# The first tile's x: half of it by selection products instead of transfers, and three steps moved behind the first MLP units

## The chip, the cores and the metric

The kernel runs on one core of a Trainium2 chip. Its metric is the device time of one execution in microseconds, the median over several executions. A core has TensorE (matrix products, into eight PSUM banks), VectorE, ScalarE and GpSimd (elementwise work), and SyncE (SP), which here only issues transfers.

## The reference, cut

Attention with a delta rule over 768 steps, for 4 batches of 8 heads, then two MLPs on 3072 tokens.

```python
k_n = k / (norm(k) + 1e-6)                       # B, H, S, D = 4, 8, 768, 48
for t in range(S):
    y[:, :, t] = q[:, :, t] @ state
    v_old = state^T k_n[t]
    state = state + beta[t] * outer(k_n[t], v[t] - v_old)
x = y.transpose(0, 2, 1, 3).reshape(3072, 384)
x = ((x @ w_a) * (x @ w_b)) @ w_out              # d_ff 1536
h = x @ w_in                                     # d_ff 2048
out = (max(h, 0) + alpha * min(h, 0)) @ w_out2
```

## The kernel before, in words

The steps of a sequence are cut into 12 chunks of 64, and two chunks form a pair. For a pair the kernel makes gram products of k and q, solves a triangular system on VectorE (the "solver", steps `IN`, `ROW`, `XT`), and then walks a chain per chunk: `H1` to `H4` give the corrected values u, `HY` the chunk's y, `HS` the new state. One pair gives one tile of 512 tokens (128 steps of 4 batches) to the MLPs. There are 6 tiles.

The MLPs work on x transposed, as `x_hi` and `x_lo`: three parts (`kc`) of 128 features by 512 tokens, each split into a rounded half and its remainder, so that a product is made of three fast ones (L508, L509, L510). One tile has 68 units: `A` and `BB` (x by w_a and w_b, nine products of 512 columns), `O`, then `H` and `Y` for the second MLP. The order of everything is written out by hand in one list, `seq`, and each engine walks through that list and picks its own steps. While the MLP units of one tile run, the pair after it is worked on beside them (`beside`), so only the first pair stands alone at the front.

`HY` leaves y in `y_sb` with the features of a head on the lines of one half, in an order of its own. To become x, ten pieces (`x_parts`) must be put on other partitions of `x_raw`. Before the change transfers do all of it (`x_rows`, L392): the first chunk's from SP's queue in step `("XL", 0, 0, T)`, the second chunk's from the queues of SP, ScalarE and GpSimd at once in `("XL", 0, T, P)`. Step `XS` then rounds `x_raw` into `x_hi` on ScalarE (L946) and subtracts on VectorE into `x_lo` (L1221), one part at a time, and `A` waits for `xl_ok` ahead of each part.

Steps `F` (L639) are filler products of ones, which nothing reads: they keep TensorE at work while it waits. In the second chunk's chain there were three behind each of six steps and ten more at its end.

Around the front's end stand some steps for the second pair: `KI` 1 (the inverse norms, and beta by them, four small VectorE instructions), `GM` 2 and `GM` 3 (the gram products by beta, one VectorE instruction of 1024 columns each, L1106), `HE` 1 (the state after the second chunk, L1211 and L1216). `DG` (L912, ScalarE) copies the diagonal blocks of the grams into `dgc` for the second solver; it waits for `GM`. `dgc` is also written for the first solver, which reads it once at its start (L1004).

```python
for c, kinds in enumerate((("H2", "H3", "H4", "HS", "HY"), ("H1", "H2", "H3", "H4", "HY", "HS"))):
    for kind in kinds:
        seq += [(kind, c)] + [("F", 0, 1)] * (3 * (c > 0 or kind not in ("HS", "HY"))) + beside0.get((c, kind), [])
seq += [("XL", 0, T, P), ("LV", 2), ("LV", 3), ("WT", 2)] + [("F", 0, 1)] * 10 + [("XS", 0, kc) for kc in range(KC)] + [("HE", 1), ("GM", 3)]
```

Of the kernel before, what the change touches and what calls it, by code (L numbers as in the profile page):

```python
# [5 lines left out]
ALU = mybir.AluOpType  # L6
ACT = mybir.ActivationFunctionType
AX = mybir.AxisListType
F32 = mybir.dt.float32
F32R = mybir.dt.float32r  # L10

P = 128


def build(nc, q, k, v, beta, wa, wb, wo, win, wout, alpha, out):
# [31 lines left out]
    with ctx:  # L47
        def sb(name, shape, dt=F32, stack=ctx):
            return stack.enter_context(nc.sbuf_tensor(name, shape, dt))
# [10 lines left out]
        spare, kn_bank, b0_bank = (bank[0], bank[2]), bank[3], bank[5]  # L60

        ident = sb("ident", [P, P])

# [50 lines left out]
        pt1 = [sb(f"pt1_{i}", [P, UH, T]) for i in range(2)]  # L114
        dgc = sb("dgc", [P, SB, SB])
        blk = sb("blk", [P, SB, SB])
        inv = sb("inv", [P, SB, SB])
# [37 lines left out]

        x0_ld, xp_ld = [sem(f"x0_ld{kc}") for kc in range(KC)], [sem(f"xp_ld{kc}") for kc in range(KC)]
        e_ok, f_ok, g_ok, gh_ok, gl_ok = (sem(n) for n in ("e_ok", "f_ok", "g_ok", "gh_ok", "gl_ok"))
# [92 lines left out]
        for n in range(1, ROWS + 1):  # L250
# [4 lines left out]
        beside0 = {(0, "H2"): [("PT", 0, 1, 1)], (0, "H3"): [("KS", 2), ("SQ", 3)], (0, "HY"): [("XL", 0, 0, T)], (1, "H1"): [("PT", 1, 0, 0), ("WS", 0)], (1, "H2"): [("PT", 1, 1, 0), ("WS", 1)],  # L255
                   (1, "H3"): [("PT", 1, 1, 1), ("WS", 2)], (1, "H4"): [("KS", 3), ("KN", 1), ("WS", 3), ("WT", 0), ("WT", 1)],
                   (1, "HY"): [("KI", 1), ("GM", 2)]}
        for c, kinds in enumerate((("H2", "H3", "H4", "HS", "HY"), ("H1", "H2", "H3", "H4", "HY", "HS"))):
            for kind in kinds:
                seq += [(kind, c)] + [("F", 0, 1)] * (3 * (c > 0 or kind not in ("HS", "HY"))) + beside0.get((c, kind), [])  # L260
        seq += [("XL", 0, T, P), ("LV", 2), ("LV", 3), ("WT", 2)] + [("F", 0, 1)] * 10 + [("XS", 0, kc) for kc in range(KC)] + [("HE", 1), ("GM", 3)]

# [15 lines left out]
        def beside(p):  # L278
# [3 lines left out]
            if p > 1:  # L282
                for n, g in enumerate(TR_ORDER):
                    at[(0, 1, 2, 4)[n // 2]].append(("TR", p, g))
                for g in range(2):
                    at[3 + 4 * g].append(("GG", 2 * p, g))
                    at[5 + 4 * g].append(("GG", 2 * p + 1, g))
            else:

                at[35].append(("PM", 2))  # L290
                at[46].append(("PM", 3))
# [93 lines left out]

        X_SP, X_ACT, X_POOL = (0, 3, 7), (1, 4, 9), (2, 5, 6, 8)
        XP = [[sum(1 for n, x in enumerate(x_parts()) if x[2] == kc and (n in X_POOL) == gp) for kc in range(KC)] for gp in range(2)]

        def x_rows(queue, p, lo, hi, some, loaded):
            yv = y_sb[:].rearrange("p (b u) s -> p b u s", b=B)  # L390
            for h, e, kc, row, n in [list(x_parts())[m] for m in some]:
                queue.dma_start(x_raw[row:row + n, kc].rearrange("p (b s) -> p b s", b=B)[:, :, lo:hi],  # L392
                                yv[T * y_half(h) + e:T * y_half(h) + e + n, :, h // 2, lo:hi]
                                ).then_inc(loaded[kc] if lo else loaded, 16)

# [28 lines left out]
        def _(sp):  # L424
            for st in seq:
# [51 lines left out]
                elif kind == "WT":  # L477
                    n = st[1]
                    sp.wait_ge(lo_ok, n + 1)
                    sp.dma_start(split[n], w_two[:, n % RG].bitcast(F32).rearrange("p i c -> p (i c)")).then_inc(w_st[n % RG], 16)  # L480
                elif kind == "XL":
                    _, p, lo, hi = st
                    if p == 0:
                        sp.wait_ge(y0_free, 4 if lo else 2)
                        if lo:
                            x_rows(sp, p, lo, hi, X_SP, x0_ld)
                            continue
                    else:
                        for b in range(2):
                            sp.wait_ge(*is_free(b, "HY", 2 * p + 1))  # L490

                        sp.wait_ge(unit_ok, NU * (p - 1) + last_ab + 1)
                    x_rows(sp, p, lo, hi, range(NX), x_ld)
# [12 lines left out]
        def _(pe):  # L506
# [21 lines left out]
            for st in seq:  # L528
# [171 lines left out]
                elif kind == "HY":  # L700
# [28 lines left out]
                    for j in range(UH):  # L729
                        for h in range(2):  # L730
                            mm = pe.matmul(to(1, j, h), su[:, c % 2, h, j, :], kz(p)[:, j, e, 1 + h, :], start=True, stop=True)  # L731
                        if j >= UH - 2:
                            mm.then_inc(y0_full if c < 2 else full[j % 2], 1)
                elif kind in ("A", "BB"):
                    _, i, f = st
# [68 lines left out]
        def _(act):  # L804
# [5 lines left out]
            for st in seq:  # L810
# [109 lines left out]
                elif kind == "HY":  # L920
# [5 lines left out]
                    for b in range(1 if c < 2 else 2):  # L926
                        if c < 2:
                            act.wait_ge(y0_full, 2 * c + 1)
                        else:
                            act.wait_ge(*is_full(b, *st))  # L930
                        act.copy(y_rows(b, e), (y0_bank if c < 2 else att)[b][:, :].rearrange("p (b u t) -> p b u t", b=B, t=T)
                                 ).then_inc(y0_free if c < 2 else free[b], 1)
                elif kind == "XL" and st[1] == 0 and st[2]:
                    act.wait_ge(y0_free, 4)
                    x_rows(act, *st[1:], X_ACT, x0_ld)
                elif kind == "WS":
                    n = st[1]
                    act.wait_ge(w_ld[n % RG], 16 * (n // RG) + 16)
                    act.copy(w_hi[:, n % RG], w_raw[:, n % RG]).then_inc(hi_ok, 1)  # L939
                elif kind == "XS":  # L940
                    _, i, kc = st
                    act.wait_ge(x_ld, 16 * NX * (i + 1))
                    if i == 0:
                        act.wait_ge(x0_ld[kc], 16 * XP[0][kc])
                        act.wait_ge(xp_ld[kc], 16 * XP[1][kc])
                    act.copy(x_hi[:, kc], x_raw[:, kc]).then_inc(xh_ok, 1)  # L946
# [36 lines left out]
        def _(dve):  # L983
# [80 lines left out]
            for st in seq:  # L1064
# [140 lines left out]
                elif kind == "HS" and st[1] != 1 or kind == "HE":  # L1205
# [9 lines left out]
                    for h, rows in enumerate(LOW):  # L1215
                        ins = dve.tensor_tensor(su[rows, then, h], su[rows, now, h], chained(1)[rows], ALU.add)  # L1216
                    ins.then_inc(free[1], 1)
                elif kind == "XS":
                    _, i, kc = st
# [38 lines left out]
        def _(pool):  # L1258
# [31 lines left out]
            for c in range(2):  # L1290
                for rows, w, h, t in token_parts():
                    pool.dma_start(v_raw[rows, c, w], unit_view(v, h, c)[t, w]).then_inc(v0_ld[c], 16)
            for st in seq:
                kind = st[0]
                if kind == "VS":
# [8 lines left out]
                    else:  # L1304
# [3 lines left out]
                                       ALU.mult).then_inc(v_ok, 1)  # L1308
                elif kind == "XL" and st[1] == 0 and st[2]:
                    pool.wait_ge(y0_free, 4)  # L1310
                    x_rows(pool, *st[1:], X_POOL, xp_ld)
                elif kind == "WS":
# [27 lines left out]
```

## Time and profile before

| | |
|---|---|
| median of 3 runs | 1036.54 us (1035.1 to 1036.68) |
| the profiled execution | 1036.0 us |
| its span (first to last instruction) | 1034.3 us |
| TensorE, VectorE, ScalarE, GpSimd busy | 1012.0, 570.6, 406.1, 123.0 us |
| granted TensorE clock, mean | 0.993 of 2.4 GHz |

The profile is one execution. Its times count from the start of the span. A row of the timeline gives the start, the duration, the engine, the line of the kernel, the operation, what is written and read, and how many equal instructions were merged. A granted clock of 1.00 is 2.4 GHz and 0.50 is 1.2 GHz.

### The profile page before, as it was taken

How to read it: one execution, taken by the hardware profiler on the slowest of the kernel's cores; microseconds unless marked ns; L12 is line 12 of the kernel's file. 1: busy time of each engine (PE TensorE's matmuls, PEld its weight loads, DVE VectorE, ACT ScalarE, POOL GpSimd, SP SyncE). 2: the span in 40 equal slices, each digit the busy share in tenths (PEclk: the TensorE clock that was granted, in tenths of full speed). 3: DMA queues.
4: the chain of work that ended last, by engine and by line, in shares of the span. 5: the costliest groups of instructions: out<-in, count | busy, mean ns of one | idle time of the engine just before them, and what ended most of it. 6: DMA issues, size and time to landing. Idle time of an engine off the chain costs nothing.

```text
span 1034.3 us, 24023 instructions
## 1 busy us (share of the span) xinstructions
PE 1012.0 (98%) x10069; PEld 849.0 (82%) x10069; DVE 570.6 (55%) x885; ACT 406.1 (39%) x773; POOL 123.0 (12%) x127
## 2 busy tenths in 40 slices
PE   6889999999999999999999999999999999999998
PEld 5558888897888888887888787889788888888898
DVE  7977864554785443586344487445368633322433
ACT  4625445563314344323345322435331433321443
POOL 4335754440000010000001000001000000000000
PEclk8899999999999999999999999999999999999999
DMA  9739996796965665886557596457556446766662
GB/s 132 158 87 328 316 323 222 232 316 199 249 203 162 163 204 182 217 234 174 158 161 233 162 262 183 150 161 216 181 169 197 145 148 188 226 193 193 184 194 78
DMA packets 191690, 203.80 MB, mean 197 GB/s; under 512 B 109168, under 2 KB 139120, under 8 KB 191584
## 3 DMA queue, kind: packets, MB, share of 16 engines
q1 hardware_dynamic: 188896, 200.88, 66.4%
q8 instruction: 81, 1.33, 0.5%
q0 software_dynamic: 928, 1.03, 0.5%
q10 hardware_dynamic: 1760, 0.36, 0.2%
q14 instruction: 25, 0.20, 0.1%
HBM read 166.04 MB, written 31.46 MB: 191 GB/s over the span
## 4 chain that ended last, share of the span: by engine, by line
PE 93%; DVE 4%; ACT 1%; issue 1%; DMA 0%; DVEq 0%; ACTq 0%
PE bank L508 28%; PE bank L510 27%; PE bank L509 27%; PE bank L625 2%; PE bank L731 1%; PE bank L650 1%; PE bank L681 1%; PE bank L678 1%; PE bank L696 1%; PE bank L537 1%; PE bank L675 1%; PE bank L725 1%; PE bank L728 1%; PE bank L639 1%; DVE prod L1054 1%
## 5 line engine op out<-in xcount | busy, mean ns | idle before, releaser
L964 ACT CAST g_hi<-g_sb 128x512 fp32r<-128x512 f32 x168 | 104.2, 620 | 250.3 <-DVE g_sb L1232 159.0
L508 PE MATMUL bank<-x_hi,w_two 128*128 128x512 f32 x432 | 171.4, 397 | 1.2 <-DVE x_lo L1221 1.2
L1237 DVE SCALAR_TENSOR_TENSOR g_sb<-f_sb,neg_alpha,e_sb 128x512 f32<-128x512 f32 x96 | 73.7, 768 | 177.4 <-ACT f_sb L961 176.7
L510 PE MATMUL bank<-x_hi,w_two 128*128 128x512 f32 x432 | 168.5, 390 | 0.0
L509 PE MATMUL bank<-x_lo,w_two 128*128 128x512 f32 x432 | 168.4, 390 | 0.0
L1243 DVE TENSOR_TENSOR g_lo<-g_sb,g_hi 128x512 fp32r<-128x512 f32 x168 | 121.0, 720 | 79.5 <-ACT g_hi L964 79.1
L510 PE MATMUL bank<-w_two,g_lo 128*128 128x384 f32 x384 | 129.4, 337 | 0.0
L508 PE MATMUL bank<-w_two,g_hi 128*128 128x384 f32 x384 | 129.2, 336 | 0.0
L509 PE MATMUL bank<-w_two,g_hi 128*128 128x384 f32 x384 | 128.8, 335 | 0.0
L1232 DVE TENSOR_TENSOR g_sb<-e_sb,bank 128x512 f32<-128x512 f32 x72 | 49.4, 687 | 137.3 <-PE bank L510 137.0
L508 PE MATMUL bank<-m_hi,w_two 128*128 128x512 f32 x288 | 118.1, 410 | 0.1
L510 PE MATMUL bank<-m_hi,w_two 128*128 128x512 f32 x288 | 113.4, 394 | 0.0
L509 PE MATMUL bank<-m_lo,w_two 128*128 128x512 f32 x288 | 113.3, 393 | 0.0
L960 ACT ACTIVATE e_sb<-bank 128x512 f32<-128x512 f32 x96 | 57.4, 598 | 132.4 <-PE bank L510 132.3
L953 ACT COPY e_sb<-bank 128x512 f32<-128x512 f32 x72 | 42.4, 588 | 148.0 <-PE bank L510 147.9
L508 PEld LDWEIGHTS bank<-x_hi,w_two 128*128 128x128 f32 x432 | 81.1, 188 | 19.4 <-issue 3.0
L510 PEld LDWEIGHTS bank<-x_hi,w_two 128*128 128x128 f32 x432 | 81.1, 188 | 17.3
L509 PEld LDWEIGHTS bank<-x_lo,w_two 128*128 128x128 f32 x432 | 81.2, 188 | 15.7
L1316 POOL TENSOR_TENSOR w_two<-w_ring,w_two 128x384 fp32r<-128x384 f32 x68 | 80.6, 1201 | 90.6 <-ACT w_two L939 90.4
L508 PE MATMUL bank<-g_hi,w_two 128*128 128x512 f32 x216 | 85.7, 397 | 0.3 <-DVE g_lo L1243 0.3
L509 PE MATMUL bank<-g_lo,w_two 128*128 128x512 f32 x216 | 84.2, 390 | 0.0
L510 PE MATMUL bank<-g_hi,w_two 128*128 128x512 f32 x216 | 84.2, 390 | 0.0
(152 smaller groups left out, 1537.1 us busy)
## 6 DMA issues: line engine op xcount, KB each, us to landing
w_two<-split_scratch SPq DMA_DIRECT2D x340, 384.0 KB, 3.5
split_scratch<-w_two SPq DMA_DIRECT2D x68, 384.0 KB, 4.5
w_ring<-in_moe_w_out_dram SPq DMA_DIRECT2D x28, 192.0 KB, 4.3
q_tok<-in_q_dram SPq DMA_DIRECT2D x24, 192.0 KB, 4.9
out_dram<-o_sb SPq DMA_DIRECT2D x24, 192.0 KB, 3.5
k_tok<-in_k_dram SPq DMA_DIRECT2D x23, 192.0 KB, 4.6
w_ring<-in_moe_w_in_dram SPq DMA_DIRECT2D x16, 192.0 KB, 3.7
x_raw<-y_sb SPq DMA_DIRECT2D x30, 96.0 KB, 2.4
```

The lines of the kernel that those rows point to most:

```text
L508: pe.matmul(dst, lhs_hi, rhs_hi, start=start, stop=False)
L509: pe.matmul(dst, lhs_hi, rhs_lo, start=False, stop=False)
L510: return pe.matmul(dst, lhs_lo, rhs_hi, start=False, stop=stop)
L537: mm = pe.transpose(bk[:, j, i], src[:, 2 * g + j].rearrange("p h t -> p (h t)"), ident[:])
L625: mm = pe.matmul(bk[hf][tok(hf, h), 2 * T * j:2 * T * (j + 1)].rearrange("p (i t) -> p i t", t=T), kt(p, hf, w, e, rows), both, start=True ...
L953: act.copy(e_sb[:, f % 2], h_bank[0][:, :]).then_inc(e_ok, 1)
L960: act.activation(e_sb[:, f % 2], h_bank[f % 2][:, :], ACT.Relu).then_inc(e_ok, 1)
L964: act.copy(g_hi[:, j % GR], g_sb[:, j % GR]).then_inc(gh_ok, 1)
L1232: dve.tensor_tensor(g_sb[:, j % GR], e_sb[:, f % 2], h_bank[1][:, :], ALU.mult).then_inc(g_ok, 1)
L1237: dve.scalar_tensor_tensor(g_sb[:, j % GR], f_sb[:, f % 2], neg_alpha[:, f:f + 1], e_sb[:, f % 2], ALU.mult, ALU.add).then_inc(g_ok, 1)
L1243: dve.tensor_tensor(g_lo[:, s], g_sb[:, s], g_hi[:, s].bitcast(F32), ALU.subtract).then_inc(gl_ok, 1)
L1316: pool.tensor_tensor(w_lo[:, r], w_raw[:, r], w_hi[:, r].bitcast(F32), ALU.subtract).then_inc(lo_ok, 1)
```

## The change

- The second chunk's y of the first tile no longer goes through transfers. A matrix of ones and zeros, `pick`, is built once by GpSimd in the columns of `dgc` that are unused between the two solvers (cleared, then ten small copies out of `ident`). New step `XP`: for each part, two f32 products of 256 columns with `pick` as weights and y as the moving side put the rows of that part into a bank (`x_bank`).
- New step `XE`: the first chunk's half of each part, which still comes by transfers, is rounded and subtracted by itself. `XS` of the first tile now works on the second chunk's half, out of the bank.
- `KI` 1 and `GM` 2 go behind `XS`, `GM` 3 behind the second MLP unit, `HE` 1 behind the fifth.
- The second chunk's `HY` and `HS` have no fillers behind them, and the ten at the end are gone.
- The ten transfers of the second chunk, and the semaphores for them, are gone.

```diff
+        x_bank = (bank[0], bank[1], bank[5])
...
+        pick = dgc[:].rearrange("p u i -> p (u i)")[:, 0:2 * DM].rearrange("p (kc i c) -> p kc i c", kc=KC, i=2)
...
-                   (1, "H3"): [("PT", 1, 1, 1), ("WS", 2)], (1, "H4"): [("KS", 3), ("KN", 1), ("WS", 3), ("WT", 0), ("WT", 1)],
-                   (1, "HY"): [("KI", 1), ("GM", 2)]}
+                   (1, "H3"): [("PT", 1, 1, 1), ("WS", 2)], (1, "H4"): [("KS", 3), ("KN", 1), ("WS", 3), ("WT", 0), ("WT", 1)]}
...
-                seq += [(kind, c)] + [("F", 0, 1)] * (3 * (c > 0 or kind not in ("HS", "HY"))) + beside0.get((c, kind), [])
-        seq += [("XL", 0, T, P), ("LV", 2), ("LV", 3), ("WT", 2)] + [("F", 0, 1)] * 10 + [("XS", 0, kc) for kc in range(KC)] + [("HE", 1), ("GM", 3)]
+                seq += [(kind, c)] + [("F", 0, 1)] * (3 * (kind not in ("HS", "HY"))) + beside0.get((c, kind), [])
+
+        seq += [("LV", 2), ("LV", 3), ("WT", 2)] + [(kind, 0, kc) for kind in ("XP", "XE", "XS") for kc in range(KC)]
+        seq += [("KI", 1), ("GM", 2)]
...
             else:
+                at[1].append(("GM", 3))
+                at[4].append(("HE", 1))
...
-        X_SP, X_ACT, X_POOL = (0, 3, 7), (1, 4, 9), (2, 5, 6, 8)
-        XP = [[sum(1 for n, x in enumerate(x_parts()) if x[2] == kc and (n in X_POOL) == gp) for kc in range(KC)] for gp in range(2)]
...
+        yv = y_sb[:].rearrange("p (b u) s -> p b u s", b=B)
+
+        def x_chunk(x, kc, e):
+            return x[:, kc].rearrange("p (b s) -> p b s", b=B)[:, :, T * e:T * e + T]
+
+        def x_put(kc):
+            return x_bank[kc][:, 0:B * T].rearrange("p (b t) -> p b t", b=B)
...
# TensorE
+                elif kind == "XP":
+                    kc = st[2]
+                    pe.wait_ge(pick_ok, 1)
+                    pe.wait_ge(y0_free, 4)
+                    for i in range(2):
+                        mm = pe.matmul(x_put(kc), pick[:, kc, i], yv[:, :, kc + i, T:P], start=i == 0, stop=i == 1)
+                    mm.then_inc(xb_full, 1)
...
# ScalarE
-                elif kind == "XL" and st[1] == 0 and st[2]:
-                    act.wait_ge(y0_free, 4)
-                    x_rows(act, *st[1:], X_ACT, x0_ld)
...
+                elif kind == "XE":
+                    kc = st[2]
+                    act.wait_ge(x_ld, 16 * NX)
+                    act.copy(x_chunk(x_hi, kc, 0), x_chunk(x_raw, kc, 0)).then_inc(xe_ok, 1)
+                elif kind == "XS" and st[1] == 0:
+                    kc = st[2]
+                    act.wait_ge(xb_full, kc + 1)
+                    act.copy(x_chunk(x_hi, kc, 1), x_put(kc)).then_inc(xh_ok, 1)
...
# VectorE
+                elif kind == "XE":
+                    kc = st[2]
+                    dve.wait_ge(xe_ok, kc + 1)
+                    dve.tensor_tensor(x_chunk(x_lo, kc, 0), x_chunk(x_raw, kc, 0), x_chunk(x_hi, kc, 0).bitcast(F32), ALU.subtract)
+                elif kind == "XS" and st[1] == 0:
+                    kc = st[2]
+                    dve.wait_ge(xh_ok, kc + 1)
+                    dve.tensor_tensor(x_chunk(x_lo, kc, 1), x_put(kc), x_chunk(x_hi, kc, 1).bitcast(F32), ALU.subtract
+                                      ).then_inc(xl_ok, 1)
...
# GpSimd, behind the first loads of v
+            pool.wait_ge(dgp_ok, 1)
+
+            pool.wait_ge(solve, 1)
+            pool.memset(dgc[:].rearrange("p u i -> p (u i)")[:, 0:2 * DM], 0.0).then_inc(gz, 1)
+            pool.wait_ge(gz, 3)
+            for h, e, kc, row, n in x_parts():
+                ins = pool.tensor_copy(pick[:, kc, h // 2 - kc, row:row + n], ident[:, T * y_half(h) + e:T * y_half(h) + e + n])
+            ins.then_inc(pick_ok, 1)
...
-                elif kind == "XL" and st[1] == 0 and st[2]:
-                    pool.wait_ge(y0_free, 4)
-                    x_rows(pool, *st[1:], X_POOL, xp_ld)
```

## Rows read from the trace of the kernel before

**Rows 1.** The page, part 1: busy time, share of the span, instructions.
```profile
PE 1012.0 (98%) x10069; PEld 849.0 (82%) x10069; DVE 570.6 (55%) x885; ACT 406.1 (39%) x773; POOL 123.0 (12%) x127
```

**Rows 2.** Stretches: length, each engine's busy us, granted clock, DMA share, GB/s.
```profile
72.50:1030.00 957.50, 954.96 (x8754) 809.66 (x8755) 512.16 (x791) 373.55 (x696) 94.27 (x74) 1.00 0.68 202
```

**Rows 3.** The chain of work that ended last, 66 to 72.4 us: start, duration, what.
```profile
66.84 0.70 DVE y_sb L1179
67.56 3.35 DMA x_raw<-y_sb
70.98 0.63 ACT x_hi L946
71.63 0.70 DVE x_lo L1221
```

**Rows 4.** Timeline of TensorE, 66 to 75 us.
```profile
66.72 0.82 PE L639 MATMUL bank<-warm 128*128 128x512 bf16 x3
68.34 2.98 PE L639 MATMUL bank<-warm 128*128 128x512 bf16 x13
72.47 0.47 PE L508 MATMUL bank<-x_hi,w_two 128*128 128x512 f32 x1 [1.15 <-DVE x_lo L1221]
...
74.75 0.40 PE L508 MATMUL bank<-x_hi,w_two 128*128 128x512 f32 x1
74.98 0.40 PE L509 MATMUL bank<-x_lo,w_two 128*128 128x512 f32 x1
```

**Rows 5.** Timeline of TensorE: f32 transposes at 32 us, L731 at 54 us.
```profile
32.23 0.27 PE L537 MATMUL bank<-ident,k_tok 128*128 128x128 f32 x1
32.34 0.27 PE L537 MATMUL bank<-ident,q_tok 128*128 128x128 f32 x1
...
54.42 1.10 PE L731 MATMUL bank<-kz,su 128*48 128x64 f32 x32
```

**Rows 6.** Groups by line, ScalarE, 30 to 110 us: busy, mean ns, idle before.
```profile
L894 ACT COPY gs<-bank 128x256 f32<-128x256 f32 x8 | 3.0, 373 | 1.3 <-PE bank L625 1.3
```

**Rows 7.** Timeline of SP's queue, 56 to 79 us.
```profile
56.29 8.43 SPq L392 DMA_DIRECT2D x_raw<-y_sb  x10
...
70.18 8.39 SPq L457 DMA_DIRECT2D v_raw<-in_v_dram  x12
```

**Rows 8.** Timeline of VectorE, 67 to 79 us.
```profile
67.45 0.17 DVE L1085 TENSOR_SCALAR knorm<-knorm 128x32 f32<-128x32 f32 x1
...
68.66 1.23 DVE L1106 TENSOR_TENSOR gs<-gs,beta_all 128x1024 f32<-128x1024 f32 x1
...
78.47 0.69 DVE L1243 TENSOR_TENSOR g_lo<-g_sb,g_hi 128x512 fp32r<-128x512 f32 x1 [0.69 <-ACT g_hi L964]
```

**Rows 9.** Timeline of GpSimd, 3 to 46 us.
```profile
3.43 0.41 POOL L1268 COPY swapped<-ident 128x64 f32<-128x64 f32 x2
...
3.92 1.38 POOL L1272 MEMSET su<- 128x1536 f32 x1
...
44.06 1.48 POOL L1306 TENSOR_TENSOR r_sb<-v_raw,knorm 128x768 f32<-128x768 f32 x1 [11.43 <-issue]
```

**Rows 10.** Timelines of VectorE (first and second solver) and GpSimd at 90 us.
```profile
20.41 0.26 DVE L1011 TENSOR_TENSOR prod<-blk,inv 128x100 f32<-128x100 f32 x1
...
89.94 1.07 DVE L1011 TENSOR_TENSOR prod<-blk,inv 128x100 f32<-128x100 f32 x1
91.05 0.26 DVE L1015 TENSOR_REDUCE inv<-prod 128x20 f32<-128x100 f32 x1
...
89.72 2.17 POOL L1316 TENSOR_TENSOR w_two<-w_ring,w_two 128x384 fp32r<-128x384 f32 x2 [2.37 <-ACT w_two L939]
```

**Rows 11.** Stretches, as rows 2; the seventh figure (before two of DMA) is the granted clock.
```profile
14.80:18.00 3.20, 0.04 (x2) 0.07 (x3) 2.38 (x4) 2.77 (x7) 0.32 (x1) 1.00 0.97 148
...
18.50:19.00 0.50, 0.50 (x17) 0.43 (x13) 0.42 (x3) 0.00 (x0) 0.00 (x0) 0.57 1.10 217
...
32.25:32.50 0.25, 0.25 (x4) 0.24 (x4) 0.25 (x1) 0.00 (x0) 0.25 (x1) 1.00 1.02 150
```

More of the change, by code:

```diff
@@ L154, in build @@
         x_ld, xh_ok, xl_ok = sem("x_ld"), sem("xh_ok"), sem("xl_ok")
-        x0_ld, xp_ld = [sem(f"x0_ld{kc}") for kc in range(KC)], [sem(f"xp_ld{kc}") for kc in range(KC)]
+        pick_ok, xb_full, xe_ok = sem("pick_ok"), sem("xb_full"), sem("xe_ok")
         e_ok, f_ok, g_ok, gh_ok, gl_ok = (sem(n) for n in ("e_ok", "f_ok", "g_ok", "gh_ok", "gl_ok"))
@@ L384, in build, with x_rows @@
         NX = len(list(x_parts()))
-        X_SP, X_ACT, X_POOL = (0, 3, 7), (1, 4, 9), (2, 5, 6, 8)
-        XP = [[sum(1 for n, x in enumerate(x_parts()) if x[2] == kc and (n in X_POOL) == gp) for kc in range(KC)] for gp in range(2)]
-        def x_rows(queue, p, lo, hi, some, loaded):
-            yv = y_sb[:].rearrange("p (b u) s -> p b u s", b=B)
-            for h, e, kc, row, n in [list(x_parts())[m] for m in some]:
+        yv = y_sb[:].rearrange("p (b u) s -> p b u s", b=B)
[3 more added lines that the diff above has]
+            return x_bank[kc][:, 0:B * T].rearrange("p (b t) -> p b t", b=B)
+        def x_rows(queue, lo, hi):
+            for h, e, kc, row, n in x_parts():
                 queue.dma_start(x_raw[row:row + n, kc].rearrange("p (b s) -> p b s", b=B)[:, :, lo:hi],
                                 yv[T * y_half(h) + e:T * y_half(h) + e + n, :, h // 2, lo:hi]
-                                ).then_inc(loaded[kc] if lo else loaded, 16)
+                                ).then_inc(x_ld, 16)
         def load_tok(queue, kind, p, b):
@@ L483, in _ @@
                     if p == 0:
[L484 to L487, printed above, removed]
+                        sp.wait_ge(y0_free, 2)
                     else:
@@ L492, in _ @@
                         sp.wait_ge(unit_ok, NU * (p - 1) + last_ab + 1)
-                    x_rows(sp, p, lo, hi, range(NX), x_ld)
+                    x_rows(sp, lo, hi)
                 elif kind == "OS":
@@ L942, in _ @@
                     act.wait_ge(x_ld, 16 * NX * (i + 1))
-                    if i == 0:
-                        act.wait_ge(x0_ld[kc], 16 * XP[0][kc])
-                        act.wait_ge(xp_ld[kc], 16 * XP[1][kc])
                     act.copy(x_hi[:, kc], x_raw[:, kc]).then_inc(xh_ok, 1)
@@ L1292, in _ @@
                     pool.dma_start(v_raw[rows, c, w], unit_view(v, h, c)[t, w]).then_inc(v0_ld[c], 16)
+            pool.wait_ge(dgp_ok, 1)
+            pool.wait_ge(solve, 1)
+            pool.memset(dgc[:].rearrange("p u i -> p (u i)")[:, 0:2 * DM], 0.0).then_inc(gz, 1)
+            pool.wait_ge(gz, 3)
+            for h, e, kc, row, n in x_parts():
+                ins = pool.tensor_copy(pick[:, kc, h // 2 - kc, row:row + n], ident[:, T * y_half(h) + e:T * y_half(h) + e + n])
+            ins.then_inc(pick_ok, 1)
             for st in seq:
```

## The prediction

> **What bounds the kernel now.** I read the page first: TensorE is busy for 98% of the span, VectorE for 55% [rows 1], so TensorE is the engine to follow, and the question is where its work is not useful work. The table of stretches answers it: from 72.5 to 1030 us TensorE is busy for 954.96 of 957.50 us [rows 2]. The two MLPs run without a hole there, so the end of the kernel is the moment at which the MLP starts plus a fixed amount of TensorE work. An earlier start of the first MLP unit must come out at the end: 2.5 us of idle time in all is no cushion that could swallow it.
>
> What decides that start is in the chain of waits before 72.5 us [rows 3]: VectorE's copy of the second chunk's y (0.70, done at 67.54), the transfer of that y into x_raw (3.35), ScalarE's rounding (0.63), VectorE's remainder (0.70), then the first MLP product. TensorE's own list [rows 4] shows what it did meanwhile: 3 fillers from 66.72, the state's products, 13 fillers from 68.34, and the first MLP product at 72.47. It is busy, but with products that nothing reads. The first unit (A0, nine products) then loses a little to its second and third remainder: the first product of its successor BB0 stands at 74.75, which is 2.28 us later, although nine products 0.23 apart (74.75 to 74.98) are 2.07. I take BB0's start, 74.75, as the mark to compare.
>
> **The change, part by part.**
>
> All that comes before the y copy stays. TensorE no longer issues three fillers between y and the state's products. From 66.72 to 68.34 it ran three fillers (13 took 2.98 less the drain of the last, 0.22 each) and the state's products [rows 4], so these need 1.62 - 0.66 = 0.96 and are issued by 67.68. The copy of y ends at 67.54, and a TensorE product starts 0.14 after the VectorE instruction that it waits for (72.33 to 72.47, [rows 3, 4]): 67.68 too. I let the selection products (XP) start at 67.70.
>
> There are 6 of them, plain f32, 256 columns each. The trace has no such shape. It shows that an f32 product is two instructions: the 16 of L731 in a chunk are 32 in the row [rows 5]. XP becomes 12. The price of a column: the 128-column f32 transposes at full clock start 0.11 us apart [rows 5], which is 0.22 for 256 columns, 2.64 for twelve. Bounds: at the fillers' rate (512 columns in 0.22) an instruction would be 0.11, twelve 1.3; L731's 32 instructions of 64 columns took 1.10 us in two halves of the array side by side, 69 ns each, hence 0.275 for 256 and 3.3 for twelve. I take 2.64, since the transposes are f32 and use the whole array as XP does. The 16 fillers removed cost and give nothing: they stood in the wait.
>
> A0 is queued behind all six, so it starts at 67.70 + 2.64 = 70.34. The last third of its input is the tight one. XP's last instruction starts at 70.12 and has drained by about 70.4; ScalarE rounds 256 columns of a bank (0.373 at that size [rows 6]); VectorE subtracts (0.26 for 100 columns [rows 10] and 0.70 for 512 [rows 3], so by interpolation 0.43); then 0.14, and 0.05 for the hand-overs: 71.4. A0 wants it after six products, at 70.34 + 1.38 = 71.72: hidden, with 0.3 to spare. With the durations of the full width (0.63 and 0.70) it would come at 71.9, a loss of 0.2.
>
> The first chunk's half of x (XE) is converted ahead of this: three roundings and three subtractions, about 0.4 each. Its ten transfers are issued by SP from 56.29 over 8.43 us [rows 7], the last at about 63.9; the second chunk's landed within 3.35 of y's being ready, issue and all [rows 3], so I count them landed by 67.3. XE then holds ScalarE until 68.6 and VectorE until 69.2; XP's first third is full only at 68.8. VectorE has room, because KI and GM 2, which it ran from 67.45 to 69.89 [rows 8], are moved. The cover is XP; without it the 1.2 us would stand on the path.
>
> BB0 therefore starts at 70.34 + 2.07 = 72.41 against 74.75: **2.34 us gained**.
>
> Moved work: KI 1 and GM 2 (2.44 us of VectorE [rows 8]) start when the last remainder is done, about 71.3, and end at 73.8. Who waits for them is ScalarE's first copy of the second pair's diagonal blocks, which stands behind A0's bank copy (unit done 72.4, copied by 73.1) and one weight rounding (73.6). It waits 0.2, and the work queued behind it on ScalarE is not late: BB0's product follows on VectorE at 74.5, GM 3 (1.23) after it, and the first unit's g_lo is done by 77.2, while the first O product comes behind four units of 2.07, at 78.6. Before, g_lo was done at 79.16, 6.7 us after A0's start [rows 8]; now 6.9. Were this cover of 1.4 us gone, each us would cost one. HE 1 goes behind the fifth unit; its result is wanted first at the 32nd.
>
> Transfers: the second chunk's ten disappear from the queues of SP (3), ScalarE (3) and GpSimd (4). SP goes on to v's twelve transfers about 4.4 us before 70.18 [rows 7], and so does every weight load and store behind them, while TensorE wants the weights 2.3 us earlier. Nothing there gets later.
>
> GpSimd gets new work at the front: clearing 768 columns of dgc and ten small copies. It had been idle for 11.43 us before 44.06 [rows 9], so this begins at 32.63. The clearing is 0.7 (1536 columns took 1.38), a copy 0.2 (two in 0.41) [rows 9]: done by about 36, wanted at 67.7. It cannot bring anything, but it can cost: VectorE is in the solver then, and the solver is on the path. A 100-column product of the solver with two SBUF tensors took 0.26 alone and 1.07 when it started inside a GpSimd instruction of 1.08, that is until this was over; the reduction of 100 columns inside the next one kept its 0.26 [rows 10]. Between 33.4 and 36 the solver has three products, each of which can meet one copy of 0.2: 0 to 0.6; if all copies hit it, 2.0. I take 0.2, some half a copy for two of three. The Trainium skill, page SBUF — State Buffer, section SBUF: two separate sides, has the rule that a VectorE instruction with two SBUF inputs and a GpSimd one that reads SBUF shut each other out for a whole instruction, whichever starts first. The trace agrees (1.07 against 1.08); by that rule no more than the three copies' 0.6 could be lost, a gain of 1.7 at least.
>
> **The sum.** 2.34 - 0.2 = 2.1 us. The profiled execution took 1036.0 us (span 1034.3, and 1.7 around it) and would take 1033.9. It lies 0.5 below the median of the runs, 1036.54, from which I forecast **1034.4**. A measurement of this kernel can tell about 0.2%, 2.07 us, from no change; the forecast lies almost on that line.
>
> **Rivals.**
>
> *The products are dearer.* With 3.3 us for XP, A0 starts 0.66 later and the gain is 2.1 - 0.66 = 1.4, with late evictions 1.2: about 1035.2. For it: L731's 69 ns. Against: the transposes, at XP's width.
>
> *GpSimd slows the solver throughout.* If all ten copies hit VectorE, 2.0 are lost, 0.3 is left: 1036.2. Against: half of the solver's instructions are reductions.
>
> *The products are cheaper.* With 1.3 us for XP the limit becomes ScalarE (XE, then the three parts), and A0 starts at 69.6: 0.7 more, 1033.7. Against: no f32 row runs at a column a cycle.
>
> *TensorE's clock falls to its lower level.* This one ends slower. Sixteen fillers go. At the front of this kernel the granted clock fell in the stretch from 18.5 to 19.0, at about 18.6, after 3.2 us with 0.04 of work, and was back at full in the stretch from 32.25 [rows 11]: 13.6 us at 1.2 instead of 2.4 GHz. If the same came at about 67, MLP work would lose half of it, 6.8, and the kernel take 1036.5 + 6.8 - 2.1 = 1041.2; from 4.2 us at the lower level on, no gain is left. Against: from 66.72 to A0 no hole is left at all, only the fillers that stood in the wait go with it, and XP is dense.
>
> *It is given back later*, in longer waits for weights or the moved gram work: 1036.5. Against: rows 2 and the cover of 1.4 us.
>
> **How the numbers follow.** Forecast 0.62 (gain 1.6 to 2.7; I put 0.38 of it beyond 2.07 and 0.24 within), dearer products 0.10, slowed solver 0.06, cheaper products 0.12, clock 0.06, given back 0.04. Faster: 0.38 + 0.12 = 0.50. Same: 0.24 + 0.10 + 0.06 + 0.04 = 0.44. Slower: 0.06. The range leaves out the clock and part of the ends: from 1033.3 (the cheapest products, less 0.4 for the scatter of a median) to 1036.3 (the slowed solver).
>
> **What would show it.** Right: twelve XP instructions about 0.22 apart from about 67.9 (with the solver's 0.2), the first MLP product at 70.5, BB0's at 72.6, a granted clock of 1.00 there, the solver's last instruction at 44.15 instead of 43.95. Wrong: XP's spacing near 0.11 or 0.28; a hole before A0's last third; the solver's products between 33 and 36 longer by over 0.6 in all; a wait before the first O product; a granted clock of 0.5 after 67.

## The result, and the profile after

The changed kernel takes 1033.85 us (median of 20 runs, 1033.08 to 1036.07), the kernel before 1035.59 (20 runs, 1035.03 to 1036.68). The ratio is 0.9982, 95% interval 0.9976 to 0.9988: faster by 1.9 us by the ratio, 1.7 by the two medians, with an interval that lies on both sides of the 0.2% that the prediction named. The forecast was 2.1 us less, 1034.4; the time lies 0.55 below it and inside the range. Measured again on two chips, numbers 5 and 9, the same change gave 0.9979 (0.9970 to 0.9987) and 0.9977 (0.9969 to 0.9986).

The page of the changed kernel, part 1, and the table of stretches (columns as in [rows 2]):

```profile
PE 1010.7 (98%) x10065; PEld 849.8 (82%) x10065; DVE 570.2 (55%) x888; ACT 406.2 (39%) x776; POOL 123.2 (12%) x134
...
66.00:72.00 6.00, 5.97 (x119) 5.27 (x115) 3.35 (x9) 2.94 (x8) 1.00 (x1) 1.00 0.75 198
...
72.50:1028.00 955.50, 952.94 (x8748) 808.30 (x8747) 511.76 (x791) 372.80 (x695) 94.14 (x74) 1.00 0.67 202
```

TensorE is idle for 2.56 us behind 72.5, as before (2.5, [rows 2]), so whatever was gained ahead of the MLP is kept. The granted clock is 1.00 at the hand-over. The chain of waits there, which answers to [rows 3]:

```profile
67.09 0.86 PE bank L705 x64
67.99 2.83 PE bank L748 x12
70.81 0.23 PE bank L517
```

Transfer, ScalarE and VectorE are gone from the chain as this view gives it. It runs through TensorE alone: the state's products (L705), twelve instructions of XP (L748), the MLP (L517). For XP's start that is one side of a near tie, and the other side came last. The last state product began at 67.75 and VectorE's y copy was done at 67.84; XP starts 0.15 behind the copy, the hand-over of 0.14 that the other rows show. And before the change a filler started about 0.14 after the last of those products. So the copy held XP up longer than those products did, by about 0.1. TensorE's timeline, against [rows 4]:

```profile
67.99 2.83 PE L748 MATMUL bank<-y_sb,dgc 128*128 128x256 f32 x12
70.46 0.58 PE L517 MATMUL bank<-x_hi,w_two 128*128 128x512 f32 x1
70.88 0.40 PE L518 MATMUL bank<-x_lo,w_two 128*128 128x512 f32 x1
...
72.70 0.39 PE L517 MATMUL bank<-x_hi,w_two 128*128 128x512 f32 x1
```

The twelve begin at 67.99 and the first MLP product at 70.46; the next, at 70.88, stands 0.42 behind that one and not 0.23. So the first still stood beside XP's last instruction, and I count its start as 0.23 ahead of the next, 70.65. XP then holds TensorE for 2.66 us, 0.22 each. BB0's first product is at 72.70, 74.75 before. VectorE's and ScalarE's timelines, against [rows 8]:

```profile
33.92 0.43 DVE L1065 TENSOR_TENSOR prod<-blk,inv 128x256 f32<-128x256 f32 x1
...
43.53 2.09 DVE L1079 STREAM_TRANSPOSE xt<-inv 128x1024 f32<-128x1024 f32 x1
...
67.15 0.69 DVE L1197 COPY y_sb<-bank 128x512 f32<-128x512 f32 x1 [1.50 <-PE bank L740]
67.95 1.10 DVE L1239 TENSOR_TENSOR x_lo<-x_raw,x_hi 128x256 fp32r<-128x256 f32 x3
...
71.26 0.43 DVE L1243 TENSOR_TENSOR x_lo<-bank,x_hi 128x256 fp32r<-128x256 f32 x1 [0.44 <-ACT x_hi L960]
...
72.81 1.23 DVE L1124 TENSOR_TENSOR gs<-gs,beta_all 128x1024 f32<-128x1024 f32 x1
...
76.76 0.68 DVE L1270 TENSOR_TENSOR g_lo<-g_sb,g_hi 128x512 fp32r<-128x512 f32 x1
```

```profile
67.51 1.02 ACT L956 CAST x_hi<-x_raw 128x256 fp32r<-128x256 f32 x3
...
70.85 0.37 ACT L960 CAST x_hi<-bank 128x256 fp32r<-128x256 f32 x1 [0.49 <-PE bank L748]
...
74.07 1.25 ACT L928 COPY dgc<-gs 32x512 f32<-32x512 f32 x2 [0.17 <-DVE gs L1124]
```

XE (L956, L1239) is over before XP's results come. The last third's remainder is done at 71.69 and wanted at 72.03: 0.2 to spare behind the 0.14 of hand-over. ScalarE waits 0.17 for the moved GM 2 (L1124, done 74.04), and g_lo is done at 77.44, 7.0 us after A0's start.

The account from mark to mark, in the two profiles:

| stretch | before | after | difference |
|---|---|---|---|
| start to the solver's start | 16.65 | 16.23 | -0.42 |
| solver, to its last instruction | 27.30 | 27.30 | 0 |
| from there to the second y copy | 22.89 | 23.62 | +0.73 |
| y copy to BB0's first product | 7.91 | 5.55 | -2.36 |
| BB0's first product to the end of the span | 959.55 | 959.50 | -0.05 |
| span | 1034.3 | 1032.2 | -2.1 |

The first difference, ahead of the solver, comes before the change does anything: five profiles of the two kernels start the solver anywhere from 16.20 to 16.65. The third line was in no forecast. The experiments ask first whether it belongs to the change.

### The profile page after: what moved, and what is told of

The parts are those of the page before. It is cut to its first block, busy times and chain, and to the rows that moved or that the text cites. A ratio compares the mean times of both kernels' runs of the same rounds, so it can differ in the third digit from the quotient of the medians.

```text
span 1032.2 us, 24007 instructions
## 1 busy us (share of the span) xinstructions
PE 1010.7 (98%) x10065; PEld 849.8 (82%) x10065; DVE 570.2 (55%) x888; ACT 406.2 (39%) x776; POOL 123.2 (12%) x134
## 4 chain that ended last, share of the span: by engine, by line
PE 93%; DVE 4%; ACT 1%; issue 1%; DMA 1%; DVEq 0%; SPq 0%; ACTq 0%
PE bank L517 28%; PE bank L519 27%; PE bank L518 27%; PE bank L634 2%; PE bank L740 1%; PE bank L659 1%; PE bank L705 1%; PE bank L690 1%; PE bank L687 1%; PE bank L546 1%; PE bank L684 1%; PE bank L734 1%; PE bank L737 1%; DMA k_tok<-in_k_dram 1%; DVE prod L1072 1%
## 5 line engine op out<-in xcount | busy, mean ns | idle before, releaser
L517 PE MATMUL bank<-x_hi,w_two 128*128 128x512 f32 x432 | 171.3, 396 | 0.0
L517 PE MATMUL bank<-w_two,g_hi 128*128 128x384 f32 x384 | 129.2, 337 | 0.0
L517 PE MATMUL bank<-m_hi,w_two 128*128 128x512 f32 x288 | 118.1, 410 | 0.1
L517 PEld LDWEIGHTS bank<-x_hi,w_two 128*128 128x128 f32 x432 | 81.1, 188 | 17.5 <-issue 1.4
L517 PE MATMUL bank<-g_hi,w_two 128*128 128x512 f32 x216 | 85.7, 397 | 0.3 <-DVE g_lo L1270 0.3
```

What stands on the lines that cost most here:

```text
L517: pe.matmul(dst, lhs_hi, rhs_hi, start=start, stop=False)
```

## The experiments

One number is used throughout: the time from the start of VectorE's copy of the second chunk's y to BB0's first product ("y to BB0"). It leaves out all that happens earlier.

### The change again, three times in all

No edit: the changed kernel again, on chips 5 and 9.

> The changed kernel once more, as a control. Theory 1 (the gain is the wait from y's copy to the first MLP products, shortened by 2.3 us, and nothing else of the change has a price): the stretch from the start of the y copy to BB0's first product is again 5.5 to 5.6 us (7.91 before), and the ratio is 0.9975 to 0.9985. In the profile of the change the stretch ahead of that, from the solver's last instruction to the y copy, was 0.73 longer than before (23.62 against 22.89). Theory 1 takes this for the scatter of one execution: here it may be anything from 22.9 to 23.7. Rival, the change itself makes that stretch longer (the GpSimd copies, or where instructions lie): it is 23.6 again, within 0.1.

> The change once more, beside x_mixed on the same chip. Theory 1: ratio 0.9978 to 0.9984; y copy to BB0 5.5 to 5.6; the stretch from the solver's last instruction to the y copy anywhere between 22.8 and 24.1, since kernels with the same instructions there gave both.

Measured: 1033.87 us against 1036.22, ratio 0.9979; and 1034.08 against 1036.39, ratio 0.9977. y to BB0 was 5.59 in both profiles. The stretch ahead of it was 23.00 and 23.36, where the first profile had 23.62. One place where executions differ is the set of products of step H4 in the first chunk (64 instructions). TensorE's timeline of the changed kernel's first profile, then of the second:

```profile
49.70 1.22 PE L690 MATMUL bank<-r_sb,xt 32*32 32x48 f32 x64 [0.43 <-DVE r_sb L1207]
```

```profile
49.94 0.88 PE L690 MATMUL bank<-r_sb,xt 32*32 32x48 f32 x64 [0.43 <-DVE r_sb L1207]
```

The same program, the same wait ahead of it, and 0.34 us more in one execution. In the second chunk the same set took 1.23 in the first profile and 0.93 in the second. So 0.62 of the 0.73 comes and goes with the execution.

That does not make it independent of the change. The eleven profiles with XP lie from 22.85 to 24.09, 23.36 on average, and eight of them are 23.36 or longer. (One of the eight, the kernel with GpSimd's sums below, had a granted clock of 0.72 on average from 44 to 50 us, 1.00 in the others.) The three without XP are 22.83, 22.87 and 22.89, with 0.93 for the second chunk's set in each. All are written with the same TensorE instructions in this stretch. The slow sets were seen only in kernels with XP, and three profiles without it are too few to say that they never come there. Up to half a microsecond may so be a price of the change, by a way that was not found; it would take from the gain at the hand-over, and the time of the runs, which includes it, is 1.9 to 2.4 us less by the ratios.

### The kernel before again

> One more profile of the kernel before. If the scatter of the stretch from the solver's last instruction to the y copy (22.89 in the first profile) is one of executions, it may be anything from 22.8 to 24.1; from the y copy to BB0 it is 7.5 to 7.9, by when the transfers land.

Measured: one execution of 1035.27 us. The stretch was 22.87, y to BB0 7.73: the transfer took 3.08 in the chain, where [rows 3] have 3.35. So the gain of the hand-over is 7.73 to 7.91 less 5.55 to 5.59, 2.1 to 2.4 us, by how the transfers land.

### XP made twice

```diff
-                    for i in range(2):
-                        mm = pe.matmul(x_put(kc), pick[:, kc, i], ...)
+                    for _ in range(2):
+                        for i in range(2):
+                            mm = pe.matmul(x_put(kc), pick[:, kc, i], ...)
```

> The six selection products are each made twice, the second time over the first in the same bank; the result is the same. Theory 1 (XP stands wholly on the path, 12 instructions at 0.22): 12 instructions more cost 2.6 us, A0 starts 2.6 later than in the change, the time is about 0.5 us above the kernel before (ratio 1.0002 to 1.0008). Rival, the conversions of ScalarE and VectorE or the landing of the first chunk set the start of A0: less than 1.5 us more.

Measured: 1036.18 us, ratio 1.0004 (0.9995 to 1.0013), 2.3 above the change on the same chip. y to BB0 8.17, which is 2.58 to 2.62 more than the change. TensorE's timeline:

```profile
67.44 5.42 PE L749 MATMUL bank<-y_sb,dgc 128*128 128x256 f32 x24
72.51 0.58 PE L517 MATMUL bank<-x_hi,w_two 128*128 128x512 f32 x1
```

Twelve instructions more cost what the first twelve cost. XP stands on the path with its whole length, and the rival, a start set by the conversions, is out.

### KI 1 and GM 2 back ahead of the conversion

```diff
-        seq += [("LV", 2), ("LV", 3), ("WT", 2)] + [(kind, 0, kc) for kind in ("XP", "XE", "XS") for kc in range(KC)]
-        seq += [("KI", 1), ("GM", 2)]
+        seq += [("LV", 2), ("LV", 3), ("WT", 2), ("KI", 1), ("GM", 2)] + [(kind, 0, kc) for kind in ("XP", "XE", "XS") for kc in range(KC)]
```

> KI 1 and GM 2 stand ahead of XE and XS again (for VectorE straight behind the y copy); GM 3 and HE 1 stay behind the MLP units. Theory 1 (the move is needed, it keeps 2.4 us of VectorE out of the way of XE and XS): VectorE is at them until 70.3, then needs 3 x 0.37 for XE and 3 x 0.43 for XS. A0's first third is ready at 71.8, its last at 72.7: A0 1.4 later than in the change, ratio 0.9990 to 0.9997. Rival, the move has no part in it (TensorE's six products hide it): ratio as in the change, 0.998.

Measured: 1034.95 us, ratio 0.9992 (0.9982 to 1.0001), 1.1 above the change on the same chip. y to BB0 6.66. Timeline of VectorE, then of TensorE:

```profile
68.89 1.23 DVE L1123 TENSOR_TENSOR gs<-gs,beta_all 128x1024 f32<-128x1024 f32 x1
70.03 1.09 DVE L1238 TENSOR_TENSOR x_lo<-x_raw,x_hi 128x256 fp32r<-128x256 f32 x3
```

```profile
71.60 0.47 PE L516 MATMUL bank<-x_hi,w_two 128*128 128x512 f32 x1 [0.87 <-DVE x_lo L1242]
```

VectorE's part of XE is 2.1 us later than in the change, and TensorE, done with XP, has stood idle for 0.87 when the first remainder comes. Half of the gain needs the move.

### The moves alone, in the kernel before

```diff
-                   (1, "HY"): [("KI", 1), ("GM", 2)]}
...
-        seq += ... + [("XS", 0, kc) for kc in range(KC)] + [("HE", 1), ("GM", 3)]
+        seq += ... + [("XS", 0, kc) for kc in range(KC)] + [("KI", 1), ("GM", 2)]
...
+                at[1].append(("GM", 3))
+                at[4].append(("HE", 1))
```

> The kernel before with KI 1 and GM 2 behind XS, GM 3 behind the second unit, HE 1 behind the fifth; the transfers and fillers stay. Theory 1 (VectorE was done with KI and GM 2 at 69.89, 1.7 before it was wanted): no change, ratio 0.9995 to 1.0005. Rival (the moved gram work delays the units): 1.001 or more.

Measured: 1036.36 us against 1036.25, ratio 0.9996 (0.9987 to 1.0005): nothing that can be told. y to BB0 was 7.56 in its profile, 0.2 to 0.35 below the two of the kernel before, with a transfer of 2.62 in the chain; three profiles don't tell whether the quieter VectorE has part in that.

### The fillers back

```diff
-                seq += [(kind, c)] + [("F", 0, 1)] * (3 * (kind not in ("HS", "HY"))) + ...
+                seq += [(kind, c)] + [("F", 0, 1)] * (3 * (c > 0 or kind not in ("HS", "HY"))) + ...
```

> The change with the three fillers behind the second chunk's y products and the three behind its state products back. Theory 1 (the fillers stood in a wait that is now gone, so they would cost now): the first three push the state's products and with them XP, since both ended together at 67.7; the other three stand ahead of XP as well: 6 x 0.22 = 1.3 us later than the change, ratio to the kernel before 0.9990 to 0.9995. Rival, there is still a wait behind the y copy that hides them: ratio as the change, 0.998.

Measured: 1034.95 us against 1036.25, ratio 0.9984 (0.9975 to 0.9994), below the 0.9990 to 0.9995 that theory 1 named, and an interval that holds the change's own ratios too. The times of the runs do not settle it; the profile does: y to BB0 is 6.82, 1.25 more than the change. TensorE's timeline:

```profile
66.38 0.82 PE L648 MATMUL bank<-warm 128*128 128x512 bf16 x3
...
68.00 0.82 PE L648 MATMUL bank<-warm 128*128 128x512 bf16 x3
68.66 2.75 PE L748 MATMUL bank<-y_sb,dgc 128*128 128x256 f32 x12
```

Six fillers, which stood in a wait before, cost 0.21 each once the wait behind them is gone. The clock is at 2.4 GHz with and without them.

### GpSimd in the solver: copies, and sums

Ahead of the ten small copies, six copies of 512 columns out of `ident`, or four sums of it with itself, into a part of `x_hi` that nothing uses then:

```diff
+            for m in range(6):            # 4 in the second kernel
+                pool.wait_ge(extra_ok, m)
+                pool.tensor_copy(dst, src).then_inc(extra_ok, 1)      # or pool.tensor_tensor(dst, src, src, ALU.add)
+            pool.wait_ge(extra_ok, 6)
```

> Six more copies by GpSimd, of 512 columns from SBUF into a part of x_hi that nothing uses then, ahead of the ten small ones, in the solver. Theory 1 (a GpSimd instruction that reads SBUF and a VectorE one with two SBUF inputs shut each other out whole): the four or five solver products between 33 and 37 us each wait up to 0.6 us, the solver ends 1.0 to 2.5 later than in the change. Rival (a GpSimd instruction with one input does not get in the way; the small copies of the change cost nothing for that reason and not because they are short): the solver's instructions keep their durations within 0.1.

> Four sums by GpSimd with two SBUF inputs of 512 columns each, at the same place, in place of the six copies. Both theories: each stands in the way of the solver's products as the weight remainder did of the 100-column product (1.07 against 0.26). Some 1.2 to 1.5 us each, about 5 us in all, products between 33 and 39: the solver ends 1.5 to 4 us later. If not even these slow it, the row read before was something else.

Measured: 1034.08 and 1034.54 us against 1036.25, from 6 and 8 executions. The solver took 27.44 and 28.36 us, 27.30 in the change. Timelines of GpSimd and VectorE with the copies, then with the sums:

```profile
33.52 0.61 POOL L1328 CAST x_hi<-ident 128x512 fp32r<-128x512 f32 x1
...
34.95 1.00 POOL L1328 CAST x_hi<-ident 128x512 fp32r<-128x512 f32 x1
...
39.95 3.31 POOL L1331 COPY dgc<-ident 128x48 f32<-128x48 f32 x10
...
33.90 0.51 DVE L1065 TENSOR_TENSOR prod<-blk,inv 128x256 f32<-128x256 f32 x1
...
34.90 0.62 DVE L1072 TENSOR_TENSOR prod<-inv,mid 128x256 f32<-128x256 f32 x1
...
37.81 1.65 DVE L1072 TENSOR_TENSOR prod<-inv,mid 128x768 f32<-128x768 f32 x1
```

```profile
33.18 1.04 POOL L1328 TENSOR_TENSOR x_hi<-ident 128x512 fp32r<-128x512 f32 x1
...
33.23 1.54 DVE L1065 TENSOR_TENSOR prod<-blk,inv 128x512 f32<-128x512 f32 x1
...
36.43 0.81 DVE L1072 TENSOR_TENSOR prod<-inv,mid 128x256 f32<-128x256 f32 x1
```

With the sums a product of 512 columns took 1.54 (0.69 in the change) and one of 256 columns 0.81 (0.63); the solver took 1.06 us more, where the expectation had 1.5 to 4. With the copies two products grew by 0.08 and 0.13 and the solver by 0.14, although 6.4 us of copies lay beside it. Neither side of the expectation had that: the lock theory had 1.0 to 2.5 us, its rival no change over 0.1.

The single instructions show why. Which of the two starts first decides who waits.

- A copy that begins inside a product waits for it. One that meets nothing takes 0.61. The one at 34.95 began 0.05 inside the product of 34.90, and was done 0.43 behind that product's end (35.52); two more that began inside a product, at 36.02 and 38.23, were done 0.44 behind theirs. Of the ten small copies one took 1.92, beside the product of 1.96 in which it began.
- A product that begins inside a copy waits too. The one at 33.90 began 0.38 into a copy that was over at 34.13 and lost 0.08 (the copies make it stand until about 33.98, 0.15 ahead of their recorded end); the one at 37.81 began 0.26 into a copy of 0.61 and lost 0.13.
- The sums do the same. The product at 33.23 began 0.05 into a sum that was over at 34.22 and lost 0.85, as if it stood until 34.08, again 0.14 ahead of the recorded end.

So the copies were cheap because one takes 0.61 us and not 1.04, because two products met one only when much of it was over, and because most meetings fell on GpSimd. Beyond the shorter time, nothing in these rows sets a copy with its one input apart from a sum with two. In the change itself a small copy that begins well inside a product waits likewise (one of the ten took 0.42 in the first profile, 0.67 and 0.68 in two later ones, where the others took about 0.2). No product lost more than 0.01 in its first profile; in four later ones a product of 256 columns took 0.47 to 0.51 and not 0.42, and one of 512 took 0.74 and not 0.69. The solver as a whole was 27.24 to 27.33 in the nine profiles with the change's own copies, 27.22 to 27.31 in the three without: no price that can be told.

### Narrow products, side by side

```diff
-                    for i in range(2):
-                        mm = pe.matmul(x_put(kc), pick[:, kc, i], yv[:, :, kc + i, T:P], start=i == 0, stop=i == 1)
+                    for i, lo, n in (((0, 0, 64), (0, 64, 32), (1, 96, 32)), ((0, 0, 64), (1, 64, 64)), ((0, 0, 32), (1, 32, 32), (1, 64, 64)))[kc]:
+                        mm = pe.matmul(x_put(kc, lo, n), pick[:, kc, i, lo:lo + n], yv[:, :, kc + i, T:P], start=True, stop=True)
```

> Each part's rows are made by two or three narrower products into 32 or 64 columns of the array of their own, in place of two over all 128 columns; for each of them only that product is made whose y rows it needs. No sum over two, the same numbers. Theory 1 (products in different columns of the array run side by side, as the two halves of L731 seem to, and XP's time is on the path): the 16 instructions take the time of 6, 1.3 to 1.5 us instead of 2.66; then ScalarE's and VectorE's conversions become the limit, A0 starts at about 69.7, some 0.9 us earlier than in the change: ratio to the kernel before 0.9970 to 0.9976. Rival, they do not overlap: 16 at 0.21 are 3.4 us, 0.7 later than the change, ratio 0.9988.

Measured: 1034.10 us against 1036.22, ratio 0.9980 (0.9972 to 0.9989), 0.2 above the change on the same chip; y to BB0 5.85, 0.3 more. ScalarE's timeline shows when each part was full:

```profile
70.16 0.37 ACT L960 CAST x_hi<-bank 128x256 fp32r<-128x256 f32 x1 [0.69 <-PE bank L748]
70.74 0.37 ACT L960 CAST x_hi<-bank 128x256 fp32r<-128x256 f32 x1 [0.21 <-PE bank L748]
71.86 0.37 ACT L960 CAST x_hi<-bank 128x256 fp32r<-128x256 f32 x1 [0.75 <-PE bank L748]
```

The middle part (two products of 64 columns, 4 instructions) came 0.58 after the first, 0.86 in the change; the last, with three narrow products, took 1.12. Both theories missed: two products do overlap, but four instructions took 0.29 a pair and not 0.21, and where there are three the six took 0.19 each. Those six did not run three abreast. The two of 32 columns began together, and the one of 64 columns only 0.31 behind the last of them:

```profile
70.62 0.63 PE L748 MATMUL bank<-y_sb,dgc 128*32 128x256 f32 x4
...
71.18 0.65 PE L748 MATMUL bank<-y_sb,dgc 128*64 128x256 f32 x2
```

Hence the middle part alone:

> Only the middle part's two products are made narrow, each in its own 64 columns of the array; the other two parts as in the change. In xp_tiled the middle part (4 instructions) was full 0.58 after the first, against 0.86 in the change, while the parts with three narrow products gained nothing. Theory 1 (two products side by side save a third of their time, which is on the path): from the y copy to BB0's first product 5.25 to 5.35, against 5.55 to 5.59 in three profiles of the change; the time 0.3 us less, which the ratio (0.9975 to 0.9982) can't tell from the change. Rival (the saving comes back as a wait for the last third's conversion): 5.5 to 5.6, with a hole ahead of A0's seventh product.

Measured: 1033.76 us against 1036.36, ratio 0.9973 (0.9961 to 0.9984; the change's own ratios lie in this interval). y to BB0 5.51. The parts were rounded at 69.61, 70.20 and 71.25: the middle saves its 0.27 again, the last, full width as in the change, takes 1.05 in place of 0.86, and there is no hole in A0. So the saving is lost where TensorE goes from narrow to full products, which neither side had expected: the first full instruction begins at 70.08, 0.31 behind the last narrow one, and the next 0.32 behind that, where two full ones in a row are 0.22 apart. Why was not tried. 0.04 to 0.08 us are left.

### Two thirds by products, one by transfers

Edit to the change: no XP for the third part; its second half comes by three transfers (two from SP, one from GpSimd) behind the y copy; and TensorE works on the first two thirds of A0 and BB0 before it wants the third:

```diff
+                    if n == 0:
+                        for m in range(2):
+                            weights(m)
+                            for kc in range(2):
+                                pe.wait_ge(xl_ok, kc + 1)
+                                three(h_bank[m][:, :], ..., kc == 0, False)
+                    for kc in range(2 if n < 2 else 0, KC):
```

> A version to beat the change: the first two parts of x by selection products, the third part's second half by three transfers again (two from SP, one from GpSimd), and TensorE makes the first two thirds of A0 and BB0 before it wants the third. Theory 1 (XP's 0.22 per instruction is on the path; transfers that land by 3 us after y are early enough if 12 products stand between): XP ends 0.86 earlier, A0 then waits for the first remainder, about 2.05 after XP's start, so A0 starts 0.4 to 0.6 earlier than in the change; the third part is converted 0.8 after the landing at 70.5, wanted at 72.5. From the start of the y copy to the 19th MLP product (change: 5.55 + 2.05 = 7.6): 7.0 to 7.2; ratio to the kernel before 0.9973 to 0.9977, 0.0005 below the change in the same call. Rival (the third part lands late, or its issue delays XE): a hole ahead of the 13th product, no gain over the change.

Measured: 1035.31 us (1033.51 to 1038.28) against 1036.39, ratio 0.9992 (0.9983 to 1.0000); the change on the same chip 1034.08 (1033.61 to 1034.98). TensorE's timeline:

```profile
70.06 0.47 PE L521 MATMUL bank<-x_hi,w_two 128*128 128x512 f32 x1
...
74.53 0.50 PE L521 MATMUL bank<-x_hi,w_two 128*128 128x512 f32 x1
```

In the profiled execution A0 starts 2.95 after the y copy (3.31 in the change), and the third part is in time (rounded at 70.54). But A0 is now done only just ahead of BB0, and the 19th product waits for the copy of A0's bank: 7.42 after the y copy, 7.60 in the change. Of 0.36 gained 0.18 is left there, and the executions scatter over 4.8 us, the change's on the same chip over 1.4. That some of them wait for a late transfer would explain it; only one execution of it has a profile, so it is not shown. As a better version it falls.

## Why the prediction was right

Point by point.

*The bound.* Right. The MLP's part is as long as it was (959.50 against 959.55), and what was gained ahead of it came out at the end.

*XP's start.* Forecast: both limits at 67.7, for a y copy at 66.84, 0.86 after its start. Measured 0.84 (67.15 to 67.99), 0.15 behind the end of the copy; the state's products alone would have let it start about 0.1 sooner.

*XP's price.* Forecast 2.64 by the spacing of the f32 transposes, measured 2.66, and doubled 2.6. Both rivals with another price are out: the row that had the same width of the array was the right one. L731's 69 ns, with narrow products in pairs, come to 0.275 for 256 columns, near the 0.29 a pair that the narrow products measured; that it is the same loss was not tried.

*The conversions.* Forecast: hidden, with 0.3 to spare for the last third; measured 0.2. XE took 1.02 on ScalarE (forecast 1.2).

*y to BB0.* Forecast 72.41 - 66.84 = 5.57, measured 5.55 to 5.59 in three profiles; the gain 2.34, measured 2.36 against the same profile of before and 2.1 to 2.4 with the second one.

*The moved work.* Forecast: ScalarE waits 0.2, g_lo done 6.9 after A0's start, no wait of TensorE; measured 0.17, 7.0 and none. What the move is worth was said only as a cover: undone it costs 1.1 (forecast for the experiment 1.4; the conversions of the last thirds ran one behind the other without a gap, and A0 lost none inside).

*GpSimd.* This is the term that was mis-sized: 0.2 forecast, and in nine profiles with these copies no product lost more than 0.09, none two products more than 0.14 together, and the solver was no longer than without them. The prediction took half a copy of 0.2 for each of two products. Two things were left out: a copy that begins inside a product waits for it and costs VectorE nothing, and a product that comes second is released before the copy's recorded end. The reading of [rows 10] stands: the first of those two GpSimd instructions ran from 89.72 for 1.17 (1.08 is their mean) and the product's 1.07 ended at 91.01, 0.12 behind it, as the 0.26 of its own work would have it if it stood until about 90.75. The Trainium skill, page SBUF — State Buffer, section SBUF: two separate sides, says that whichever starts first keeps the ports for its whole instruction, for a GpSimd instruction that reads SBUF. The trace agrees, for copies as for sums, and in both directions: copies that began inside a product were done 0.43 to 0.44 behind its end, and products that began inside a copy or a sum lost 0.08, 0.13 and 0.85. The bound of 0.6 that the prediction drew from it held; what was lost below it hung on which instruction started first, and where in the other.

*The clock.* The rival that would have made the kernel slower did not come: 1.00 from 60 us on in every profile, but for the last microsecond in some, with the fillers and without.

*The whole.* 2.1 forecast, 1.9 by the first ratio, 2.2 and 2.4 by the next two: the three intervals overlap from 0.9976 to 0.9986. The forecast put half of its chance on more than 0.2% and 0.44 on less, since it could not tell on which side its own number would be measured; three ratios of 0.9977 to 0.9982 lie there. The absolute time owes its fit in part to luck. The forecast counted from 1036.54, the median of the first three runs of before, near the upper end of what 20 runs gave; their median is 1035.59, 0.95 lower. The difference of the two medians, 1.74, was 0.4 less than forecast. The two errors partly cancel, and 0.55 is left. Nor had the prediction the stretch ahead of the y copy, whose 0.73 in the first profile was met by 0.42 less ahead of the solver; it took that part to stay as it is.

## What to carry to other kernels

Data that has to change partitions late on the path can go through TensorE as products with ones and zeros, if TensorE would only wait otherwise: here 2.66 us of products replaced 3.1 to 3.35 us of transfer, and the 1.3 us of conversion between the transfer and the first MLP product are hidden behind them. The bound must be checked on the other engines too: half of the gain was there only because 2.4 us of VectorE work that nobody needed yet were moved out of the way. And fillers that are free in a wait are a cost from the moment the wait goes.

## What the runs showed of the hardware that was not expected

- GpSimd beside VectorE's products of two SBUF tensors: whichever started second waited, with one input on GpSimd's side as with two. Copies of 0.61 that began inside a product took 1.00 to 1.67, a small copy 1.92; products that began inside a copy lost 0.08 and 0.13, one that began just inside a sum lost 0.85. The price is a matter of lengths and starts: 6.4 us of copies cost the solver 0.14, four sums 1.06.
- Plain f32 products in separate halves of the array overlap, but only to 0.29 us a pair of 256-column instructions, against 0.22 for one of full width; two of 32 columns and one of 64 gave 0.19 for each, since the wider one did not run beside the other two; and the full-width products behind narrow ones took 1.05 for four, not 0.86, with starts of 0.31 and 0.32 before they are 0.22 apart again.
- TensorE's small products took 0.88 or 1.22 us for the same 64 instructions behind the same wait, from one execution to the next of the changed kernel. Three profiles of the very same program gave 23.00, 23.36 and 23.62 us for the stretch of 23 us that is full of them, a third of what the change brought: a comparison of two profiles has to be cut into stretches before it says anything.
